# The first pair of the first expert layer: results emptied ahead of weight splits, one low half and a wait on GpSimd

## What was changed

The SiLU of the first pair's product 2 comes earlier in ACT's program, in place of a small activation that only loaded the table. VectorE's additions for products 3, 4 and 5 of the first pair move ahead of, and between, the two weight differences of item 2. The low half of the seventh set of token operands moves from VectorE to GpSimd, and the waits on it follow. GpSimd waits for product 8 of the first pair before it makes the sums of the second pair's weights.

```diff
-    X_LO_POOL = 5
+    X_LO_DVE = 5
 
     def wait_x_lo(engine, b, n=PRODUCTS - 1):
-        if b == 0:
-            engine.wait_ge(s_x_lo, min(n + 1, X_LO_POOL))
-        if b > 0 or n >= X_LO_POOL:
-            engine.wait_ge(s_x_lo_dve, PRODUCTS * b + n + 1 - X_LO_POOL)
+        if b > 0:
+            engine.wait_ge(s_x_lo_dve, 1 + PRODUCTS * (b - 1) + n + 1)
+        elif n < X_LO_DVE:
+            engine.wait_ge(s_x_lo, n + 1)
+        else:
+            engine.wait_ge(s_x_lo_dve, 1)
+            engine.wait_ge(s_x_lo, n)
...
         split_x_hi(0, 6)
-        act.activation(table_scratch[:, :], ident[:, 0:1], ACT.Silu).then_inc(s_table)
+        silu_c11(0)
         for at in range(AHEAD):
             for i, piece in PUMP["product", 0, at]:
                 split_item_hi(i, piece)
...
-                if at == 2:
+                if at == 2 and pr > 0:
                     silu_c11(pr)
...
         add_out(0, 1)
-        split_x_lo(0, 6)
         normalise(GROUPS - 1)
-        for i, piece in PUMP["attention", UNITS + 2]:
+        add_out(0, 3)
+        for (i, piece), at in zip(PUMP["attention", UNITS + 2], (4, 5)):
             split_item_lo(i, piece)
+            add_out(0, at)
...
-                elif at in MOVED_DVE and (pr, at) != (0, 1):
+                elif at in MOVED_DVE and (pr > 0 or at > 5):
                     add_out(pr, at)
...
-                for g in range(GROUPS - LAST_TURNS - 1, GROUPS):
+                for g in range(GROUPS - LAST_TURNS - 1, GROUPS - 1):
                     scale_head(g)
+                split_first_x_lo(PRODUCTS - 1)
+                scale_head(GROUPS - 1)
...
         for pr in range(1, PAIRS):
+            if pr == 1:
+
+                pool.wait_ge(s_prod, n_prod(0, PRODUCTS + 1))
             if pr == 2:
                 scale_tokens(1)
```

## The computation

```python
def _moe_ref(x, w_gate, w_val, w_out, rms_g):      # x 1536x512, w_gate and w_val 512x1536, w_out 1536x512
    rms = np.sqrt(np.mean(x * x, axis=-1, keepdims=True) + 1e-06)
    xn = x / rms * rms_g
    g = xn @ w_gate
    silu = g * (1.0 / (1.0 + np.exp(-g)))
    val = xn @ w_val
    return (silu * val @ w_out).astype(np.float32)
```

## The kernel as it stood

| What | Before |
|---|---|
| time, median of 3 | 702.61 us (702.06 to 703.73) |
| profiled execution | 704.85 us, span 703.1 us |
| TensorE busy | 682.1 us (97%) |
| VectorE busy | 575.8 us (82%) |
| ACT busy | 456.9 us (65%) |
| GpSimd busy | 275.0 us (39%) |
| matmuls of the gated layer's products (L787) | 1008, 187.5 us, 281.3 to 568.0 us of the span |

### One profiled run, no edit

One profiled execution on the slowest core, in us unless ns is written; L12 is line 12 of the kernel. 1 busy time (PEld: TensorE's weight loads), 2 busy tenths in 40 slices (PEclk: granted clock), 3 DMA queues, 4 the chain that ended last, 5 costly groups with the idle time before them and its releaser, 6 DMA issues.

```text
span 703.1 us, 12575 instructions
## 1 busy us (share of the span) xinstructions
PE 682.1 (97%) x4127; PEld 622.6 (89%) x4127; DVE 575.8 (82%) x1078; ACT 456.9 (65%) x927; POOL 275.0 (39%) x475
## 2 busy tenths in 40 slices
PE   6999999999999998799999999999999999999997
PEld 6899999999999987799999988999999988788886
DVE  5999999999899998997667798765677767599994
ACT  4888888889888879845454446434343444477881
POOL 6455555545755586683232232313212002013211
PEclk9999999999999999999999999999999997999999
DMA  4031221214030000412211132621123446799981
GB/s 137 25 98 37 92 87 28 90 53 151 24 91 25 23 24 1 121 58 63 90 61 61 61 89 68 224 69 61 35 86 121 151 115 246 253 322 380 375 337 38
DMA packets 43716, 78.60 MB, mean 112 GB/s; under 512 B 3961, under 2 KB 22401, under 8 KB 43648
## 3 DMA queue, kind: packets, MB, share of 16 engines
q1 hardware_dynamic: 42064, 73.89, 31.8%
q0 software_dynamic: 1280, 3.65, 1.5%
q10 hardware_dynamic: 304, 0.20, 0.1%
HBM read 63.99 MB, written 8.39 MB: 103 GB/s over the span
## 4 chain that ended last, share of the span: by engine, by line
PE 57%; DVE 4%; ACT 2%; issue 2%; POOL 0%; POOLq 0%; DVEq 0%; ACTq 0%
PE psum L787 23%; PE psum L808 14%; PE psum L932 6%; PE psum L972 6%; PE psum L828 1%; PE psum L873 1%; PE psum L949 1%; DVE w_split L1339 1%; PE psum L692 1%; PE psum L819 1%; ACT x_ops L1044 1%; DVE x_ops L1315 1%; PE psum L678 1%; ACT exps L1023 1%; PE psum L909 0%
## 5 line engine op out<-in xcount | busy, mean ns | idle before, releaser
L787 PE MATMUL psum<-x_ops,w_split 128*128 128x384 f32 x1008 | 187.5, 338 | 5.0 <-DVE u L1432 1.6
L787 PEld LDWEIGHTS psum<-x_ops,w_split 128*128 128x128 f32 x1008 | 176.2, 188 | 12.3 <-DVE tokens L1432 2.3
L1339 DVE TENSOR_TENSOR w_split<-weight_raw,w_split 128x512 fp32r<-128x512 f32 (+1 forms) x158 | 139.6, 919 | 0.9 <-ACT w_split L1057 0.9
L1057 ACT CAST w_split<-weight_raw 128x512 fp32r<-128x512 f32 (+1 forms) x158 | 107.5, 725 | 17.2 <-PE psum L808 17.2
L1016 ACT CAST et_hi<-psum 128x384 fp32r<-128x384 f32 x192 | 87.8, 493 | 31.6 <-PE psum L678 31.3
L1289 DVE CUSTOM_DVE_ANT_0 masked<-psum,penalty 128x768 f32<-128x768 f32 x96 | 91.2, 950 | 15.3 <-DVE penalty L1280 7.5
L1298 DVE TENSOR_TENSOR et_lo<-psum,et_hi 128x384 fp32r<-128x384 f32 x192 | 97.2, 546 | 6.1 <-ACT et_hi L1016 5.7
L1023 ACT ACTIVATE exps<-masked,row_bias 128x768 f32<-128x768 f32 x96 | 91.8, 956 | 6.1 <-DVE row_bias L1289 6.0
L678 PE MATMUL psum<-ident,exps 128*128 128x128 f32 x576 | 92.7, 275 | 2.5 <-DVE et_lo L1298 2.1
L808 PE MATMUL psum<-w_split,act_hi 128*128 128x512 f32 x288 | 90.8, 396 | 0.0
L1682 POOL TENSOR_TENSOR weight_raw<-weight_raw 128x256 f32<-128x256 f32 x24 | 19.4, 810 | 154.6 <-DVE w_split L1339 97.3
(11 more groups left out here) (194 smaller groups left out, 1272.3 us busy)
## 6 DMA issues: line engine op xcount, KB each, us to landing
weight_raw<-in_moe_w_dram SPq DMA_DIRECT2D x46, 512.0 KB, 5.6
weight_raw<-in_moe_w_gate_dram SPq DMA_DIRECT2D x12, 512.0 KB, 3.6
weight_raw<-in_moe_w_val_dram SPq DMA_DIRECT2D x12, 512.0 KB, 3.5
weight_raw<-in_moe_w_out_dram SPq DMA_DIRECT2D x12, 512.0 KB, 3.6
q_lh<-q_hl SPq DMA_DIRECT2D x30, 192.0 KB, 3.0
xs<-in_moe_w_dram SPq DMA_DIRECT2D x9, 512.0 KB, 5.8
raw_more<-in_moe_w_dram SPq DMA_DIRECT2D x9, 512.0 KB, 5.4
v_raw<-in_v_dram SPq DMA_DIRECT2D x8, 384.0 KB, 5.0
```

The source lines that it names most:

```text
L787: m = pe.matmul(psum[:, bank_of(at), 0:HALF], weight(i + of_sums, part)[:, w], x_ops[:, n, x_part, kk], start=(n in (0, 1, 4) and kk == 0 ...
L1057: act.copy(weight(i, 0)[:, cols], raw_of(i)[:, cols]).then_inc(s_hi)
L1339: dve.tensor_tensor(weight(i, 1)[:, cols], raw_of(i)[:, cols], weight(i, 0)[:, cols].bitcast(f32), ALU.subtract).then_inc(s_lo)
```

## A guess before measuring

TensorE was taken to run product after product, stopped by two banks that VectorE or ACT must empty. A net loss of 3.5 to 4.6 us plus 1 us for the clock gave 707.5 us, range 705.2 to 710.5.

## Timing with the edit

The edit cost 0.85% of the run time.

The changed kernel took 710.83 us (median of 6 runs, 706.79 to 712.05) against 703.17 us for the kernel before, measured beside it (median of 6). The medians differ by 7.7 us; the ratio of the runs on record is 1.0085, 95% interval 1.0061 to 1.0109, which is 6.0 us (4.3 to 7.7). The forecast was 4.9 us, 707.5 after 702.61. The median of 710.83 lies 0.3 us above the top of the forecast range, while the kernel before was itself 0.6 us slower in these runs than the 702.61 us that the forecast started from.

A forecast was written before the change was run, and what follows sets the result against it.

The forecast's parts named there:

- the chain and its length: First pair: product 9 waits for copy, cast, sums and product 8; starts 4 to 5 us later, net loss 3.5 to 4.6.
- the clock: TensorE stands still about 6 us around product 9; an estimated 1 us added for a clock fall that may not come.
- the upper bound: GpSimd's four sums after product 8: 4 x 1.07 us, so product 9 starts at 300.1 us at most, an estimated 299.
- the gain up to product 8: First pair: earlier SiLU and additions let product 8 end at about 293.2 us, gaining about 1.6 us.
- The way to the other side: GpSimd's sums reach ACT before it asks, the wait is free: about 700.5 us; chance of faster 0.07.
- the removed gaps: First pair: TensorE's idle times before products 4 and 5, 1.30 and 1.60 us, which the change was to remove.

## Looking back

### Why the prediction was right, and which term was too small

**The main cause.** GpSimd was made to wait for product 8 of the first pair before it makes the second pair's weight sums. ACT casts one half of these sums ahead of the copy that frees the PSUM bank of product 9. So product 9 waits for the copy, the copy for the cast, the cast for the sums and the sums for product 8: a gap of 5.68 us in which TensorE does nothing. The wait alone, put into the kernel before, made it 1.0115 times as long (interval 1.0076 to 1.0154); the change without the wait took 1.0007 times the kernel before (0.9986 to 1.0027).

**Right: the chain and its length.** The prediction followed ACT's program order from the cast to the copy and put product 9 at 4 to 5 us later than before, less 0.5 us got back at product 10. Product 9 started 3.70 us later relative to the first product (17.40 against 13.70 us). With TensorE kept busy in the gap by 30 matmuls without use, so that the clock did not fall, the stretch from the first product to the last one for the first half of the tokens was 3.14 us longer than before. The forecast for this part was 3.5 to 4.6 us, a little too much: the four sums took 0.72 us each while VectorE stood still, where 1.07 us had been the upper bound.

**Right in size, in part by luck: the gain up to product 8.** About 1.6 us was forecast there, from the earlier SiLU and the earlier additions. Product 8 ended 11.7 us after the first product began; before, it ended at 13.5, 0.21 us ahead of product 9: about 1.8 us. But with the wait product 8 started at 10.39 us and without it, all else kept, at 11.44. So about 1.05 of the 1.8 us come from GpSimd standing still beside VectorE, which the forecast did not name, and the moved operations bring the rest.

**Too small: the clock.** The prediction said that TensorE would stand still for about 6 us and that the clock might fall, and added 1 us. The clock did fall: the granted clock was 0.50, the lower of its two levels (1.2 of 2.4 GHz), from about 295 to 305 us, after TensorE had been idle since 293.8. It cost 4.01 us of the stretch (144.80 us with the change, 140.79 with the matmuls in the gap and the clock at 1.00, one traced execution of each; the ratios to the kernel before, 1.0085 and 1.0048, put it at about 2.6 us). Some 2.3 us of the 4.01 lie in the first pair, whose last products ran at half speed (at product 1 of the second pair the kernel with the gap filled was 3.03 us behind the kernel before, counted from the first product, and the changed one 5.35). The other 1.7 came later: VectorE, fed late, fell behind, and a product of the second pair waited 1.11 us for it. This term is the main reason why the forecast was too low: the gap, net of the gains around it, cost 3.14 us and the clock 4.01, together the 7.15 us by which the stretch grew, where 3.5 to 4.6 and 1 us had been forecast. The Trainium skill, page "TensorE: Matmul & The Clock Gate", Part 1, says that in the kernels measured there the clock gate passed either four or eight of every eight pulses, never a number between. The trace agrees: windows of 2 us show 0.50 or 1.00, and values between (0.81, 0.63) only where it switches inside one.

**The way to the other side: what the removed gaps are worth.** The prediction's way to a faster kernel was that the sums reach ACT before it asks for them, the wait is free and the removed gaps stand, for about 700.5 us, 2.1 us less than before. Its condition did not hold: ACT waited 5.62 us for the sums. Two runs show what the gaps are worth. Without the wait they are worth nothing, and the kernel was as fast as before: the gaps at products 4, 5, 9 and 10 (1.30, 1.60, 0.21 and 0.44 us, together 3.55) became gaps at products 8 and 10 (2.18 and 1.39, together 3.57). VectorE was busy without a pause from 290 to 296 us there: the order of its work was changed, the work was not, apart from one low half. With the wait kept but nearly free, because both halves of the sums are cast behind the first activation, the kernel took 0.9976 times the kernel before (0.9956 to 0.9995), which is 1.7 us less and near the 2.1 us of the forecast.

**What the wait is good for.** With GpSimd silent, VectorE's four weight differences ahead of the addition for product 6 took 2.49 us; in the change without the wait, with GpSimd making its sums during a part of them, 3.11 us. The wait alone in the kernel before shows the same: four differences took 2.78 us there and 3.85 without the wait, and the gap ahead of product 5 was 0.53 us and not 1.60. That is how the wait can pay when nothing stands behind the late sums. No run cast both halves of the sums late without the wait, so how much of those 1.7 us is the wait's is not shown. The Trainium skill, page "Trainium Architecture — The Big Picture", section "What this means for kernel authors", says that VectorE and GpSimd share a port pair under an exclusive lock. The trace agrees in direction, 2.49 against 3.11 us; no run here shows the lock itself.

### What to carry to other kernels

Before you delay an engine, follow its product into the program order of whoever reads it: everything behind that reader waits too, and if one of those things frees a buffer of the engine that the delay waits for, the pipeline closes into a ring and runs empty. Moving the reader behind one such instruction only hands the wait to the next one (5.68 us at product 9 became 3.88 us at product 13); move it behind all that cannot wait (0.88 us was left then, in the next pair). Price a gap of TensorE with what the clock takes afterwards: here a gap of 5.68 us made the stretch 3.1 us longer by itself, net of what was won ahead of it and at product 10, and 4.0 us longer through the clock.

### What the runs showed of the hardware

- The clock's price went on after the clock was back: of the 4.01 us between the change and the change with its gap filled by matmuls, about 1.7 came in the second pair, as waits for VectorE (one of 1.11 us), with the granted clock at 1.00 again.
- With one half of the sums cast after the copy, TensorE stood still for 3.88 us ahead of product 13, and the granted clock was 0.50 from 300 to 302 us, behind the gap. In the change without the wait, gaps of 2.18 and 1.39 us in the same pair left it at 1.00.
- The clock did not fall at the same point of the same gap. With the change it fell about 1.4 us into the 5.68 us gap (mean 0.81 from 294 to 296 us), with the wait alone about 4.8 us into a gap of the same length (mean 0.95 from 298 to 300 us). The products behind ran at 0.50 for about 6 us in both.
- In the changed kernel ACT loaded its table for the first SiLU right behind the cast before it (1.28 us from 284.68), and the SiLU followed at 285.98, so that product 4 lost nothing to it: products 1 to 7 ran as 42 matmuls in 7.53 us.
